# Dense gate products for w2, routing per batch, front tables in parts, and a selection that compares bf16 digits

## The edit

- The tables of the two 64-point products are loaded in three parts each, and the loads of the second batch's x come behind the loads of the first units.
- VectorE transposes w2 in blocks of 32 x 32 (`w2_blocks`); TensorE multiplies each expert's w2 in 8 products of 256 columns against a block form of the router's matrix (`w2_gate2`), four experts during the units and four near their end, and turns the sums with 16 small transposes (`w2_gate2_columns`). The TensorE transposes of w2 and VectorE's copies of them are gone.
- Three of the four batches are routed between the third steps (`route_choice`, `route_count`, `route_gate`); constants are set earlier and the experts of the tiles are worked out later.
- The selection compares digits as small bf16 numbers (`select_keys`, `place`, `digits`), with the outcome stored threshold by threshold; it needs one step to take a digit instead of two or three, and two steps more behind each compare.
- TensorE multiplies an identity by itself (`fill`) at waits of the routing and of the first expert's selection.

```diff
 S1_STEPS = (2, 2, 2, 2, 1, 1, 1, 0, 0, 0)
+S1_FIRST = (0, 2, 2, 2, 3, 2, 0, 0, 0, 0)
+SLOT_PARTS = ((0, 4), (4, 12), (12, SLOTS))
 S3_STEPS = (0, 0, 0, 1, 1, 2, 2, 2, 1, 2)
 S3_LAST = (0, 0, 0, 1, 1, 1, 1, 1, 1, 1)
...
+ROUTE_AT = [PB * (b + 1) + 1 for b in range(BATCH)]
 LOWEST = -1.5e38
-W2_HALVES = (1, 1, 1, 4, 1, 1, 1, 1, 1, 1, 1, 1, 1, 1, 0, 0, 0)
+W2_UNIT = (28, 31, 34, 37)
+W2_LOAD = {20: 0, 30: 1, 33: 2, 36: 3, 39: 7}
+W2_EARLY = {31: 4, 34: 5, 37: 6}
+W2_STEP = {29: 4, 33: 5, 36: 6, 39: 7}
+FILL_STAGE3 = 16
+FILL_COUNTS = 8
+FILL_TILE = 30
+FILL_KEYS = 24
+FILL_TOTAL = 2
+FILL_ROUND = 5
 
...
         w1s = region_b[:, 0:E * KD * F].rearrange("p (e k f) -> p e k f", e=E, k=KD)
-        w2f = carve(region_a, E * KF * D + 2 * KD * D, 2 * KF * D).rearrange("p (u k d) -> p u k d", u=2, k=KF)
+        w2f = carve(region_a, E * KF * D + 2 * KD * D, KF * D)
+        w2t = [carve(region_a, E * KF * D + 2 * KD * D + KF * D, KF * D)] * 4
+        w2t += [carve(region_a, 0, KF * D), carve(region_a, KF * D, KF * D), carve(region_c, SLOTS * P, KF * D),
+                carve(region_a, 0, KF * D)]
+        w2src = [w2f] * 4 + [carve(region_b, n * KD * F, KF * D) for n in (1, 2, 3)] + [w2f]
+        gsum2 = carve(region_a, a0 - 2560, E * D).rearrange("p (e c) -> p e c", e=E)
...
 
+        def select_keys(v):
+
+            link(v, v.tensor_scalar(key.bitcast(F32), best, 0.0, None, ALU.add))
+            link(v, v.tensor_scalar(sign, key, 31, 0x7FFFFFFF, ALU.arith_shift_right, ALU.bitwise_and))
+            link(v, v.tensor_tensor(key, key, sign, ALU.bitwise_xor))
+            link(v, v.tensor_scalar(nib, key, 28, None, ALU.arith_shift_right))
+            link(v, v.tensor_scalar(place, nib, 8.0, None, ALU.add))
+
         def select_compare(v, r):
 
-            if r == 0:
-                at = search[:, 0:NTH]
-            else:
-                link(v, v.tensor_tensor(th, searchi[:, r * NTH:(r + 1) * NTH], bx.to_broadcast([P, NTH]),
-                                        ALU.bitwise_xor))
-                at = th.bitcast(F32)
-            v.tensor_tensor(geb[:, 0:NT, :], bc_e(best, NTH), bc_c(at, NTH), ALU.is_ge).then_inc(s_ge, 1)
+            v.tensor_tensor(geb[:, :, 0:NT], place.unsqueeze(1).to_broadcast([P, NTH, NT]), digits[:, :, 0:NT],
+                            ALU.is_ge).then_inc(s_ge, 1)
+            if r < DIGITS - 1:
+                link(v, v.tensor_scalar(nib, key, 24 - 4 * r, 15, ALU.arith_shift_right, ALU.bitwise_and))
+                link(v, v.scalar_tensor_tensor(ahead, nib, 1.0 / 16.0, place, ALU.mult, ALU.add))
 
...
             v.wait_ge(s_tot, hops_after(s, r))
-            if r == 0:
-                link(v, v.tensor_scalar(bxa, ps[:, 7, 0:1], float(1 << 28), -float(1 << 31), ALU.mult, ALU.add))
-                link(v, v.tensor_scalar(bxs, bxa, 31, 0x7FFFFFFF, ALU.arith_shift_right, ALU.bitwise_and))
-                link(v, v.tensor_tensor(bx, bxa, bxs, ALU.bitwise_xor))
+            if r < DIGITS - 1:
+                link(v, v.tensor_scalar(place, ahead, ps[:, 7, 0:1], 16.0, ALU.subtract, ALU.mult))
+
...
-                link(v, v.tensor_scalar(jsi, ps[:, 7, 0:1], float(1 << (28 - 4 * r)), None, ALU.mult))
-                link(v, v.tensor_tensor(bx, bx, jsi, ALU.bitwise_xor))
...
+                v.tensor_scalar(geb[:, 0, 0:NT], place, ps[:, 7, 0:1], None, ALU.is_gt)
+                link(v, v.tensor_scalar(geb[:, 1, 0:NT], place, ps[:, 7, 0:1], None, ALU.is_equal))
...
-            if e >= 2:
-                q.wait_ge(s_wt, 2 * e - 2)
-            q.dma_start(w2f[:, e % 2, :, :], A["moe_w2"][e].rearrange("(k p) d -> p k d", p=P)
-                        ).then_inc(s_wf[e % 2], 16)
+            for i in range(4):
+                q.dma_start(w2src[e][32 * i:32 * i + 32, :].rearrange("r (k d) -> r k d", k=KF),
+                            A["moe_w2"][e].rearrange("(i k r) d -> i r k d", i=4, k=KF)[i]).then_inc(s_wf[e], 16)
...
+            def load_slots(name, dst, done, i):
+                lo, hi = SLOT_PARTS[i]
+                sp.dma_start(dst[:, lo:hi, :], A[name].rearrange("p (s c) -> p s c", c=P)[:, lo:hi, :]
+                             ).then_inc(done[i], 16)
...
                 load_x(0, i)
             sp.dma_start(wc[:, 0, :, :], A["w_r"].rearrange("(k p) d -> p k d", p=P)).then_inc(s_wcin, 16)
             sp.dma_start(wc[:, 1, :, :], A["w_i"].rearrange("(k p) d -> p k d", p=P)).then_inc(s_wcin, 16)
-            sp.dma_start(region_c[:, 0:SLOTS * P], A["dft64"]).then_inc(s_d64, 16)
+            load_slots("dft64", dft64, s_d64, 0)
+            load_slots("idft64", idft64, s_i64, 0)
             sp.dma_start(ident[:, :], A["ident"]).then_inc(s_gin, 16)
...
             for i in range(3):
                 store_stage1(0, i)
-                load_x(1, i)
-            load_units(0)
-            sp.dma_start(region_c[:, SLOTS * P:2 * SLOTS * P], A["idft64"]).then_inc(s_i64, 16)
+            load_slots("dft64", dft64, s_d64, 1)
+            for i in range(3):
+                sp.wait_ge(s_zst[i], 16 * GROUPS)
+            load_unit(0, 0)
+            load_unit(0, 1)
+            load_slots("idft64", idft64, s_i64, 1)
+            load_x(1, 0)
+            load_unit(0, 2)
+            load_slots("dft64", dft64, s_d64, 2)
+            load_unit(0, 3)
+            load_x(1, 1)
+            load_slots("idft64", idft64, s_i64, 2)
+            load_unit(0, 4)
+            load_unit(0, 5)
+            load_x(1, 2)
+            for q in range(6, QN):
+                load_unit(0, q)
+            sp.wait_ge(s_gz, 1)
+            for i in range(4):
+                sp.dma_start(wg2r[32 * i:32 * i + 32, :, i * E:(i + 1) * E],
+                             A["moe2_w_gate"].rearrange("(j r) e -> r j e", r=32)).then_inc(s_gin, 16)
...
-                load_w1(1 + i)
-            for e in range(4, E):
+                load_w1(5 + i)
+            load_w1(4)
+            sp.wait_ge(s_wt, 7)
+            for e in range(1, 4):
                 load_w1(e)
...
-                if u == 2 * QN:
-                    load_w2f(pool, 0)
-                    load_w2f(pool, 1)
+                if u in W2_LOAD:
+                    pool.wait_ge(s_wt, min(W2_LOAD[u], len(W2_UNIT)))
+                    load_w2f(pool, W2_LOAD[u])
+                if u == min(W2_EARLY):
+                    pool.wait_ge(s_z, PAIRS)
+                    for i in range(3):
+                        pool.wait_ge(s_zst[i], 16 * GROUPS * BATCH)
+                if u in W2_EARLY:
+                    load_w2f(pool, W2_EARLY[u])
...
-            for e in range(2, E):
-                load_w2f(pool, e)
...
-            def w2_transpose(n):
-
-                e, half = divmod(n, 2)
-                pe.wait_ge(s_wf[e % 2], 16 * (e // 2 + 1))
-                if n:
-                    pe.wait_ge(s_wtc, n)
-                for k in range(KD):
-                    for f in range(4):
-                        last = pe.transpose(ps[:, k, f * P:(f + 1) * P],
-                                            w2f[:, e % 2, 4 * half + f, k * P:(k + 1) * P], ident[:, :])
-                last.then_inc(s_wt, 1)
-
-            def w2_gate2(n):
-
-                if n == 0:
+            def fill(n, bank):
+
+                for _ in range(n):
+                    pe.matmul(ps[:, bank, 0:P], ident[:, :], ident[:, :], start=True, stop=True)
+
+            def w2_gate2(e):
+
+                if e == 0:
                     pe.wait_ge(s_zv, PAIRS // 2)
-                pe.wait_ge(s_wtc, n + 1)
-                for f in range(4):
-                    for k in range(KD):
-                        last = pe.matmul(ps[:, 3, (4 * n + f) * E:(4 * n + f + 1) * E],
-                                         w2d[:, k, f * P:(f + 1) * P], wg2[:, k, :],
-                                         start=(k == 0), stop=(k == KD - 1))
+                    pe.wait_ge(s_za, PAIRS // 2)
+                if e == len(W2_UNIT):
+                    pe.wait_ge(s_low, UN)
+                    pe.wait_ge(s_ub, UN)
+                    pe.wait_ge(s_vb, UN)
+                pe.wait_ge(s_wt, e + 1)
+                half = slice(e % 2 * D, e % 2 * D + D)
+                for j in range(D // 32):
+                    last = pe.matmul(ps[0:4 * E, (3, 4, 0, 1)[e // 2], half], wg2r[:, j, :],
+                                     w2t[e][:, j * D:(j + 1) * D], start=(j == 0), stop=(j == D // 32 - 1))
                 last.then_inc(s_wg, 1)
 
-            pe.wait_ge(s_gin, 32)
-            pe.wait_ge(s_d64, 16)
+            def w2_gate2_columns():
+
+                pe.wait_ge(s_g2c, E // 2)
+                for e in range(E):
+                    gate = ps[:, 3, e * KF * E:(e + 1) * KF * E].rearrange("p (i h c) -> p h i c", i=4, h=2)
+                    for h in range(2):
+                        last = pe.transpose(gate[:, h, :, :], gsum2[0:4 * E, e, h * P:(h + 1) * P], ident[0:4 * E, 0:4 * E])
+                last.then_inc(s_g2t, 1)
+
...
-                if u == 1:
```

(235 more changed lines are left out.)

56 lines of the change are left out of this document (11 added, 45 removed).

## What the kernel has to compute

```python
def mixing(x):  # x is (4, 2496, 256)
    X = rfft(x, axis=1)
    Yr, Yi = Xr @ w_r - Xi @ w_i + b_r, Xr @ w_i + Xi @ w_r + b_i
    y = irfft(soft_threshold(Yr) + 1j * soft_threshold(Yi))      # lam = 0.01
    x = y.reshape(9984, 256)
def moe_1():  # top-1 of 8 experts by x @ w_gate + modality_bias[modality_id]
    for e in range(8):
        out[mask_e] = softmax_weight[mask_e] * (relu(x[mask_e] @ w1[e]) @ w2[e])
def moe_2():  # all (token, expert) logits sorted, greedy assignment, 1248 tokens per expert
    logits = x @ moe2_w_gate
    for idx in argsort(-logits.flatten()):
        if token is free and expert has room: assign
    out[mask_e] = relu(x[mask_e] @ moe2_w1[e]) @ moe2_w2[e]
```

## Where the time went without the edit

| | |
|---|---|
| time, median of 3 | 1783.94 us (1776.34 to 1784.36) |
| profiled execution, its own time | 1779.8 us |
| its span in the trace | 1777.8 us |
| busy, share of the span | TensorE 90%, VectorE 62%, ScalarE 38%, GpSimd 27% |
| chain that ended last | TensorE 76%, VectorE 17%, DMA 3% |

### Its profile

One profiled execution on the slowest core, in us unless ns is written; L12 is line 12 of the kernel. 1 busy time (PEld: TensorE's weight loads), 2 busy tenths in 40 slices (PEclk: granted clock), 3 DMA queues, 4 the chain that ended last, 5 costly groups with the idle time before them and its releaser, 6 DMA issues.

```text
span 1777.8 us, 35623 instructions
## 1 busy us (share of the span) xinstructions
PE 1596.1 (90%) x12748; PEld 1469.1 (83%) x12748; DVE 1106.5 (62%) x2265; ACT 677.6 (38%) x1322; POOL 472.7 (27%) x441
## 2 busy tenths in 40 slices
PE   2899999997679999999999972699999999989998
PEld 0788889886279999999999972588888897979998
DVE  1464435223666776676677666887777778686751
ACT  0223333211046676676666640223131313131331
POOL 1121211100044434434434410305050413222252
PEclk7899999776589999999999985799999999999999
DMA  8667754655034444444444420111111111212210
GB/s 228 199 191 224 234 174 118 173 169 188 25 85 142 132 124 136 136 131 125 142 130 121 141 72 29 49 49 59 49 59 51 56 59 49 67 41 75 79 59 30
DMA packets 117286, 195.51 MB, mean 110 GB/s; under 512 B 16141, under 2 KB 94478, under 8 KB 113142
## 3 DMA queue, kind: packets, MB, share of 16 engines
q1 hardware_dynamic: 96134, 142.36, 25.1%
q0 software_dynamic: 21056, 51.80, 10.6%
HBM read 139.92 MB, written 54.19 MB: 109 GB/s over the span
## 4 chain that ended last, share of the span: by engine, by line
PE 76%; DVE 17%; DMA 3%; issue 2%; SPq 1%; ACT 0%; POOLq 0%; POOL 0%; DVEq 0%
PE ps L1173 15%; PE ps L1154 15%; PE ps L1250 10%; PE ps L1236 6%; PE ps L1017 6%; DVE region_b L599 3%; PE ps L1213 3%; PE ps L1041 3%; PE ps L1192 2%; DVE hidden_low L1755 2%; PE ps L1089 2%; PE ps L1027 2%; PE ps L1002 2%; PE ps L991 2%; PE ps L1062 2%
## 5 line engine op out<-in xcount | busy, mean ns | idle before, releaser
L945 POOL DMA_INDIRECT region_a<-rows_mixed,rows_of_tile_now x92 | 137.8, 1498 | 377.3 <-DVE rows_of_tile_now L1680 267.7
L960 POOL DMA_INDIRECT region_b<-rows_after_moe,rows_of_expert x80 | 97.3, 1217 | 501.5 <-DVE rows_of_expert L701 479.6
L1173 PE MATMUL ps<-tile_w_high,tile_hidden_high 128*128 128x264 f32 x736 | 212.9, 289 | 0.0
L1154 PE MATMUL ps<-tile_x_high,tile_w_high 128*128 128x256 f32 x736 | 209.4, 285 | 2.0 <-issue 2.0
L1154 PE MATMUL ps<-tile_x_low,tile_w_high 128*128 128x256 f32 x736 | 209.4, 284 | 0.0
L1154 PE MATMUL ps<-tile_x_high,tile_w_low 128*128 128x256 f32 x736 | 209.3, 284 | 0.0
L1173 PE MATMUL ps<-tile_w_low,tile_hidden_high 128*128 128x264 f32 x736 | 209.0, 284 | 0.0
L1173 PE MATMUL ps<-tile_w_high,tile_hidden_low 128*128 128x264 f32 x736 | 208.8, 284 | 0.0
L1250 PE MATMUL ps<-expert_w_high,hidden_high 128*128 128x256 f32 (+1 forms) x640 | 190.5, 298 | 0.0
L1697 DVE TENSOR_TENSOR tile_w_low<-region_a,tile_w_high 128x1024 fp32r<-128x1024 f32 x92 | 114.0, 1240 | 119.3 <-ACT tile_w_high L1381 118.9
L1250 PE MATMUL ps<-expert_w_low,hidden_high 128*128 128x256 f32 (+1 forms) x640 | 184.5, 288 | 0.0
(11 more groups left out here) (231 smaller groups left out, 3970.8 us busy)
## 6 DMA issues: line engine op xcount, KB each, us to landing
region_a<-in_moe_w SPq DMA_DIRECT2D x46, 1024.0 KB, 5.4
region_c<-in_moe_w SPq DMA_DIRECT2D x16, 1024.0 KB, 6.3
rows_after_moe<-region_a SPq DMA_DIRECT2D x46, 260.0 KB, 2.4
region_b<-stage_out SPq DMA_DIRECT2D x80, 128.0 KB, 3.0
stage_out<-region_a POOLq DMA_DIRECT2D x80, 128.0 KB, 3.4
region_a<-in_moe_w POOLq DMA_DIRECT2D x8, 1024.0 KB, 7.0
region_b<-in_moe_w SPq DMA_DIRECT2D x8, 1024.0 KB, 11.9
stage_out<-region_b SPq DMA_DIRECT2D x24, 320.0 KB
```

Source lines behind the costliest of these rows:

```text
L945: pool.indirect_dma_start(xs[:, s, :], None, rows1, bass.IndirectOffsetOnAxis(ap=idx_now[:, s:s + 1], axis=0), bounds_check=TP * GC, oob_i ...
L960: pool.indirect_dma_start(xg[0:m, q, :], None, rows2, bass.IndirectOffsetOnAxis(ap=list_i[0:m, q:q + 1], axis=0), bounds_check=NT * P - 1, ...
L1154: last = pe.matmul(ps[:, 1 + f // 2, f % 2 * TR:(f % 2 + 1) * TR], w[:, k, f * P:(f + 1) * P], x[:, k, :], start=(n == 0), stop=(n == len( ...
L1173: last = pe.matmul(ps[:, 5 + s, 0:DG], h[:, f, s * P:(s + 1) * P], w[:, f, :], start=(f + n == 0), stop=(f == KF - 1 and n == 2))
```

## Measured

Change in run time: +4.4%.

The changed kernel takes 1863.28 us (median, 1858.23 to 1865.32) beside 1784.15 us for the kernel before: 1.0445 of it, with a 95% interval of 1.0404 to 1.0486. It is slower by about 79 us, where 86 us less had been forecast.

What follows compares the result with a forecast made beforehand. Three stretches outside the first MoE's tiles were taken to hold the end: front table wait, slow short pieces before the first tile, selection. 12 + 42 + 12 + 8 - 14 + 12 + 22 = 94, taken as 86: 1698 us, 1660 to 1738.

Steps and rivals of the forecast that it cites:

- 12 + 22 us for the selection: Selection: about 1.1 us a round for 8 rounds alone (12 us, faster clock), 0.5 us net for 48 under matmuls (22 us).
- Strided counts: Selection's count: named only as a risk, strided counts costing what the compare saves.
- the strongest way to the other side: w2's block transposes, loads and routing steps stall full units, strided counts cancel the compare's saving: near 1800 us; slower 0.03.
- The list product, 8 us by a faster clock: List product of 29 us ahead of the first tile: loses perhaps 8 us if the fillers raise the clock.
- The compare and the digits: Selection: compare from 1.60 us to about 0.85 with bf16 operands, plus shorter digit steps.
- The front, 12 us: Front, TensorE waiting for a whole table until 62.6 us: loading in parts starts the units about 12 us sooner.
- The dense products, 3.4 us each: w2's products, 8 of 256 columns per expert: 3.4 us; four (14 us) on a full TensorE, four behind it.
- Behind the units, 42 + 12 us: Last unit to first tile: 42 us gained with third steps still waiting for ScalarE's copies; routing per batch about 12 us.

## Review

### Why the prediction was wrong

**The main cause: the count reads its columns 184 bytes apart.** The prediction let the selection gain 34 us (12 in the first search, which runs alone, and 22 in the later ones, which run under matmuls). From the first tile to the end the changed kernel lost 101.5 us. The new compare stores its outcome threshold by threshold, and the count's 60 columns then lie 92 bf16 elements apart: 23 matmuls of a count take 2.62 us, 114 ns each or 1.9 ns a column, in place of 0.67 to 0.77 us. With only the order of columns changed, so that four neighbours follow one another, the count falls back to 190 ns a matmul (289 before that) and the kernel to 1740.42 us, 123 less. In the kernel before, this way of storing alone adds 107 us (1892.57 beside 1785.24). With the old selection put back in the changed kernel it takes 1766.35 us, 1% less than before.

The Trainium skill states under "Advanced Engine Details and Errata", section "SBUF Cachelines", that SBUF is read in lines of 16 bytes and that two hits on a line are needed to hide its latency. The traces agree: single columns 184 bytes apart cost 1.9 ns each, four neighbours of 8 bytes together cost nothing extra.

**The step that failed.** The forecast 12 + 22 us for the selection were worked out from VectorE's compare and digit steps; TensorE's read of the compare's outcome stood in that sum at nothing. "Strided counts" were named only in the strongest way to the other side, at "what the compare saves" (0.75 us a round, taken from no row), which ended near 1800 us. Measured, a count cost 1.85 to 1.95 us more in each of the 48 rounds under matmuls and 1.3 us more in the 8 rounds alone, more than twice that in sum. A row that the prediction used pointed to it: the product that lists the rows of each tile takes 29.06 us in the kernel before for 88 matmuls of 184 columns, which lie 22 bf16 elements apart, 1.8 ns a column at a clock of 0.50, where contiguous columns of the count took 1.0 ns at the same clock (1.34 us for 23 x 60). Had the 1.8 ns been taken as the price of the walk, 23 x 60 columns would have been put at 2.5 us, and 48 rounds at 1.83 us more (2.5 less 0.67), 88 us. The prediction put the row down to the slow clock.

**The list product, 8 us by a faster clock.** It takes 29.06 us in both kernels, nearly all of it at a clock of 0.50 (the level of 1.2 GHz). Just ahead of it the clock was 1.00 (430 to 443 us); it had risen at 430, during a dense product and ahead of the eight fillers that start at 431, and it fell again 0.3 us into the list product. That the product's price is the walk as well is likely from the 1.8 ns a column, but a list product with neighbouring columns wasn't tried.

**The compare and the digits, right in size; the fillers, not.** 0.85 us forecast for the compare, 0.88 measured. With the order of columns changed, the new selection gains 26 us over the old one in the same kernel (1766.35 to 1740.42), where 34 was forecast: 6.7 up to the second MoE and 23.7 in it, less 5.2 ahead of the first tile, where the two kernels are alike. Some 6 of the 23.7 can be chance, as the old selection's second MoE took 6 us longer there than in the kernel before. The forecast 12 us for the first search counted on a faster clock. In the changed kernel the clock stayed at 0.56 from 1045 to 1100 us, with TensorE busy for 51 of the 55 us, beside 0.50 in the first search before. At that clock the five fillers ahead of each count take 2.43 us and end 1.2 us after VectorE's compare, so that they delay the count: a round took 6.71 us beside 5.21 before, 1.3 us of it the strided count. With four neighbours in a row the clock was 1.00 from 1060 to 1081 us, the fillers took 1.31 us and a round 3.74. Why the clock rose in one kernel and not in the other isn't shown, and the selection without fillers wasn't tried.

**The front, 12 us.** It was gained and lost again. The product that had waited for the whole table started at 50.4 us in place of 62.7, the 12 us of the forecast, but TensorE then stood still for 14.1 us at the change of batch, and the eleventh unit started at 107.6 us beside 106.7 before. In the changed kernel SyncE comes to the second batch's stores only at 79 us, after the small loads, and spends up to 3.3 us on one issue; with those loads issued by GpSimd the eleventh unit started at 101.5 us, 6 us sooner, while the first tile's 4 us (480.0 in place of 484.0) lie within its spread.

**The dense products, 3.4 us each.** Two of the four in the full units took 3.57 us, as forecast; the two behind a wait took 5.39 and 5.59 us, at a clock of 0.67 and 0.64. TensorE waited 12.4 us there for VectorE's transposes of w2, whose loads were issued one unit ahead, where the prediction had 14 us for the four products and priced no wait for them (it took 8 us off the whole sum for stalls). Products and waits make 30 of the 34 us by which the units ended later. With these loads a unit earlier the first tile came 33 us sooner (451.1 in place of 484.0), 15 of it in the units and the rest from third steps (the inverse product over 39 points with the router's logits) of 2.16 us in place of 3.71, at a granted clock of 1.00 in place of 0.50.

**Behind the units, 42 + 12 us.** From the last unit to the list product the changed kernel needs 50.7 us less, close to the forecast: 43 in the third steps and 8 in the routing behind them. That the 42 came out was luck. The prediction expected the third steps to keep waiting for ScalarE's copies, but TensorE was busy for 67 of their 72 us, and waited 1.5 us for copies; the time went to the clock, 0.50 from 382 to 424 us. Where the clock stayed high, with the loads of w2 a unit earlier, the same stretch was 69 us shorter than before.

So to the first tile 15.8 us were gained of the 60 forecast (12 + 42 + 12 + 8 - 14), and behind it 101.5 were lost where 34 should have been gained, in the trace of each kernel.

### What to carry to other kernels

When a change turns a layout around for one engine, price the reader on the other engine too, column by column: a moving operand (the one that TensorE streams past its weights) of single bf16 elements 92 apart cost 1.9 ns a column here, at half the clock and at full clock, and about 0.5 ns at full clock as soon as four neighbours were read together. Often the order of columns can be chosen so that both sides have neighbours, as the sums can be read back in any order. Divide a suspicious row of the profile by its columns, and hold it beside a contiguous one at the same clock, before it is put down to the clock. And see how long fillers take at the clock that is granted: here five of them outlasted the wait that they were to fill.

### What the runs showed of the hardware that was not expected

- A strided moving operand takes the same time at half the clock: 2.62 us for a count of the changed kernel at 0.50 and 2.62 us at 1.00. With contiguous columns the same count followed the clock in the kernel before (1.34 us at 0.50, 0.67 us at 1.00).
- Four bf16 neighbours and then a jump of 92 elements were as fast as 60 contiguous columns (190 ns a matmul in both).
- VectorE's bf16 compare of 1380 elements took 0.88 us with neighbouring writes and 6.09 us with writes 15 elements apart, 4.4 ns an element and nearly four times the f32 compare's 1.60.
